# A routed expert kernel: x gathered into the crossed layout by four indirect DMAs a tile

## What was changed

Tiles 0 and 1 are gathered into two buffers, one behind the other, and both are turned on TensorE. From tile 2 on, x is seen in DRAM as rows of 128 elements (quarters), and four indirect DMAs fetch each tile right into `x_crossed`; ScalarE no longer crosses x. The four quarter numbers of each slot are made once, by four small matmuls and one VectorE instruction. The gather of tile t+2 waits until `turn_x` of tile t+1 has read `x_crossed`, and stands in GpSimd's program ahead of the scatter of tile t. The numbering of the contraction changes to go with this: w1 and w2 are loaded with (p c) in place of (c p), the transposes read `x_crossed` and `h_crossed` with a stride, and h is saved as plain runs. Crossing h is issued in two halves, one ahead of the copy of the second lot's w1 and one behind it; the copy of the second lot's w2 is shared by VectorE and ScalarE. The last h is transposed only when both halves are saved.

```diff
 HQ = FF // PARTS
+CROSSED = 16 * PARTS
 EARLY = 2
...
             nc.vector.tensor_copy(c.own_k[:], own_k)
+            nc.vector.tensor_copy(c.own_part[:], own_b)
             ts(c.batch_sel[:], c.lane_row[:, 0:BATCH], own_b, None, ALU.is_equal)
...
     x_rows = const.x_rows.rearrange("b s q d -> (b s q) d")
+    x_quarters = const.x_rows.rearrange("b s q (to n) -> (b s q to) n", to=PARTS)
     out_rows = out.rearrange("b q d -> (b q) d")
-    w1_v = w1.rearrange("e (c p) f -> e p c f", p=P)
-    w2_v = w2.rearrange("e (c p) d -> e p c d", p=P)
+    w1_v = w1.rearrange("e (p c) f -> e p c f", p=P)
+    w2_v = w2.rearrange("e (p c) d -> e p c d", p=P)
...
     src_now, dst_now, dst_last = sb("src_now", [P, 1], I32), sb("dst_now", [P, 1], I32), sb("dst_last", [P, 1], I32)
-    xg, xgT = const.early_x[:, 0, :], sb("xgT", [P, DC, P])
+    first_x, xgT = [const.early_x[:, j, :] for j in range(2)], sb("xgT", [P, DC, P])
+    four_slots, src_f = y.rearrange("p (of q) -> p of q", of=PARTS), sb("src_f", [P, SLOTS])
+    quarter_i, quarter_now = sb("quarter_i", [P, SLOTS, PARTS], I32), sb("quarter_now", [P, PARTS], I32)
     lanes_done = in_lane[:].rearrange("p t q -> p (t q)").bitcast(F32)
...
     x_crossed = lanes_done[:, FF:FF + D].rearrange("p (of q) -> p of q", of=PARTS)
-    x_by_part = xg.rearrange("p (c to a) -> p to c a", to=PARTS, a=SUB)
-    h_by_part = h.rearrange("p (to c a) -> p c to a", to=PARTS, a=SUB)
...
     def pool_program(pool):
+        def gather_first(j, rows, done):
+            nc.gpsimd.indirect_dma_start(out=first_x[j], out_offset=None, in_=x_rows,
+                                         in_offset=bass.IndirectOffsetOnAxis(ap=rows[:, 0:1], axis=0)).then_inc(done, 16)
+
         def gather(t):
-
-            nc.gpsimd.tensor_copy(src_now[:], src_i[:, bass.ds(t, 1)])
+            nc.gpsimd.tensor_copy(quarter_now[:], quarter_i[:, bass.ds(t, 1), :].rearrange("p t of -> p (t of)"))
             pool.drain()
-            fetch(src_now)
-
-        def fetch(rows):
-            nc.gpsimd.indirect_dma_start(out=xg[:], out_offset=None, in_=x_rows,
-                                         in_offset=bass.IndirectOffsetOnAxis(ap=rows[:, 0:1], axis=0)).then_inc(gathered, 16)
+            for of in range(PARTS):
+                nc.gpsimd.indirect_dma_start(out=x_crossed[:, of, :], out_offset=None, in_=x_quarters,
+                                             in_offset=bass.IndirectOffsetOnAxis(ap=quarter_now[:, of:of + 1], axis=0)).then_inc(x_crossed_in, 16)
...
         pool.wait_ge(src_saved, 1)
-        fetch(src_i)
+        gather_first(0, src_i, gathered)
+        nc.gpsimd.tensor_copy(src_now[:], src_i[:, 1:2])
+        pool.drain()
+        gather_first(1, src_now, gathered_second)
         early_scatter(0)
         pool.wait_ge(table_saved, 1)
-        for t in (1, 2, 3):
-            if t == 1:
-                pool.wait_ge(xT_full, 1)
-            else:
-                pool.wait_ge(x_crossed_in, 16 * PARTS * (t - 1))
-            gather(t)
-            if t == 2:
-                early_scatter(1)
+        pool.wait_ge(quarters_saved, 1)
+        gather(2)
+        early_scatter(1)
         scatter(0, first=True)
...
             with pool.If(t + 2 < count):
-                pool.wait_ge(x_crossed_in, 16 * PARTS * (t + 2))
-                gather(t + 3)
+                pool.wait_ge(xT_saved_b, t + 2)
+                gather(t + 2)
                 scatter(t)
...
         pool.wait_ge(scattered, 16 * count)
-        pool.wait_ge(gathered, 16 * count + 16)
         pool.wait_ge(early_out, 16 * EARLY)
...
             if not first:
-                act.wait_ge(h_crossed_in, 16 * PARTS * t)
-            nc.scalar.activation(h_by_part[:, 0:FC // 2], h_ps[:, 0, :].rearrange("p (c to a) -> p c to a", to=PARTS, a=SUB),
-                                 ACT.Relu).then_inc(h_saved_a, 1)
-
-        def save_last_h(t):
-            act.wait_ge(h_full, 2 * t + 1)
-            act.wait_ge(h_crossed_in, 16 * PARTS * t)
+                act.wait_ge(h_crossed_in, CROSSED * t)
             nc.scalar.activation(h[:, 0:HALF], h_ps[:, 0, :], ACT.Relu).then_inc(h_saved_a, 1)
-
-        def cross_h(t, first=False):
-            act.wait_ge(h_saved_a, t + 1)
-            act.wait_ge(h_saved_b, t + 1)
-            if not first:
-                act.wait_ge(h_turned, t)
-            for to in range(PARTS):
-                act.dma_start(h_crossed[to * SUB:(to + 1) * SUB], h[:, to * HQ:(to + 1) * HQ]).then_inc(h_crossed_in, 16)
...
-        def cross_x(t, first=False):
-            act.wait_ge(gathered, 16 * (t + 1))
-            if not first:
-                act.wait_ge(x_turned, t - 1)
-            for to in range(PARTS):
-                act.dma_start(x_crossed[to * SUB:(to + 1) * SUB], x_by_part[:, to]).then_inc(x_crossed_in, 16)
+        def cross_h(t, half, first=False):
+            if half == 0:
+                act.wait_ge(h_saved_a, t + 1)
+                if not first:
+                    act.wait_ge(h_turned, t)
+            else:
+                act.wait_ge(h_saved_b, t + 1)
+            for to in range(half * PARTS // 2, (half + 1) * PARTS // 2):
+                act.dma_start(h_crossed[to * SUB:(to + 1) * SUB], h[:, to * HQ:(to + 1) * HQ]).then_inc(h_crossed_in, 16)
...
+        def copy_second2(t, first=False):
+            expert = second_of(act, t)
+            act.wait_ge(w_ready, expert + 1)
+            if first:
+                act.wait_ge(early_y_full, EARLY)
+            else:
+                act.wait_ge(y_done, t)
+            nc.scalar.activation(second2[:, W2COLS // 2:W2COLS], wbuf[:, bass.ds(weights_at(expert) + W1COLS + W2COLS // 2, W2COLS // 2)],
+                                 ACT.Copy).then_inc(second2_ready_b, 1)
+
         act.wait_ge(plan_ready, 1)
-        last = tile_count(act, less=1)
+        prior = tile_count(act, less=2)
         copy_second1(0, first=True)
         save_x(0)
-        cross_x(1, first=True)
         save_h(0, first=True)
+        cross_h(0, 0, first=True)
         copy_second1(1)
-        cross_h(0, first=True)
+        save_x(1)
+        cross_h(0, 1)
+        copy_second2(0, first=True)
         with act.Fori(1, SLOTS) as t:
-            with act.If(t < last):
-                cross_x(t + 1)
+            with act.If(t < prior):
                 save_h(t)
+                cross_h(t, 0)
                 copy_second1(t + 1)
-                cross_h(t)
-        save_last_h(last)
-        expert = second_of(act, last)
-        act.wait_ge(y_done, last)
-        nc.scalar.activation(second2[:, W2COLS // 2:W2COLS], wbuf[:, bass.ds(weights_at(expert) + W1COLS + W2COLS // 2, W2COLS // 2)],
-                             ACT.Copy).then_inc(second2_last, 1)
+                cross_h(t, 1)
+                copy_second2(t)
+        last = tile_count(act, less=1)
+        save_h(prior)
+        cross_h(prior, 0)
+        copy_second1(last)
+        cross_h(prior, 1)
+        copy_second2(prior)
+        save_h(last)
+        copy_second2(last)
         save_last_hT()
...
-        def transpose_first_x():
-            pe.wait_ge(gathered, 16)
+        def every(rows, c, n):
+            return rows.rearrange("p (j c) -> p j c", c=n)[:, :, c]
+
+        def transpose_x(t):
+            pe.wait_ge(gathered_second if t else gathered, 16)
             for c in range(DC):
-                last = nc.tensor.transpose(xT_ps[c // 2][:, c % 2 * P:(c % 2 + 1) * P], xg[:, c * P:(c + 1) * P], ident[:])
+                last = nc.tensor.transpose(xT_ps[c // 2][:, c % 2 * P:(c % 2 + 1) * P], every(first_x[t], c, DC), ident[:])
             last.then_inc(xT_full, 1)
-        def layer1(t, expert, first=0, end=2 * DC, first_tile=False):
+        def layer1(t, expert, first=0, end=2 * DC, crossed=True, first_tile=False):
             if first == 0:
...
                 pe.wait_ge(second1_ready, t + 1)
-                if first_tile:
-                    pe.wait_ge(xT_saved_a, 1)
-                    pe.wait_ge(xT_saved_b, 1)
-                else:
-                    pe.wait_ge(x_turned, t)
+                if not crossed:
+                    pe.wait_ge(xT_saved_a, t + 1)
+                pe.wait_ge(xT_saved_b, t + 1)
+                if not first_tile:
                     pe.wait_ge(h_saved_a, t)
...
             pe.wait_ge(h_saved_a, t + 1)
+            pe.wait_ge(h_saved_b, t + 1)
+            for c in range(FC):
+                last = nc.tensor.transpose(hT_ps[:, c // 4, (c % 4) * P:(c % 4 + 1) * P], every(h, c, FC), ident[:])
+                if c % 4 == 3:
+                    last.then_inc(hT_full, 1)
+
+        def layer2(t, expert):
+            pe.wait_ge(second2_ready_a, t + 1)
+            pe.wait_ge(h_turned, t + 1)
             for c in range(FC):
                 if c == FC // 2:
-                    pe.wait_ge(h_saved_b, t + 1)
-                last = nc.tensor.transpose(hT_ps[:, c // 4, (c % 4) * P:(c % 4 + 1) * P], h[:, c * P:(c + 1) * P], ident[:])
```

(81 more changed lines are left out.)

## The computation

```python
def _attn_ref(q, k, v):                     # q, k, v: (4, 8, 1152, 64)
    q_pool = q.reshape(B, H, S // 2, 2, D).mean(axis=3)
    scores = D ** -0.5 * np.matmul(q_pool, k.transpose(0, 1, 3, 2))
    attn = softmax(scores)                  # rows of 1152
    return np.matmul(attn, v)               # (4, 8, 576, 64)

def _moe_ref(x, w_gate, w_local, w1, w2):   # x: (4, 576, 512), 8 experts
    logits = np.einsum('bsd,de->bse', x, w_gate)
    local_gate = sigmoid(x @ w_local)
    for b in range(B):
        for s in range(S):
            fresh_e = int(np.argmax(logits[b, s]))
            e = fresh_e if s == 0 or local_gate[b, s] < 0.5 else prev_e
            prev_e = e
            p = softmax(logits[b, s])
            h = np.maximum(x[b, s] @ w1[e], 0.0)     # w1[e]: (512, 1024)
            out[b, s] = p[e] * (h @ w2[e])           # w2[e]: (1024, 512)
```

## Baseline

| what | value |
|---|---|
| time, median of 3 (lowest to highest) | 806.77 us (806.41 to 807.71) |
| the profiled execution: time / span | 809.22 us / 807.4 us |
| TensorE (PE) busy | 780.7 us, 97% of the span |
| VectorE (DVE) / ScalarE (ACT) / GpSimd (POOL) busy | 488.2 / 423.0 / 362.2 us |
| mean granted TensorE clock | 0.992 of full speed |
| queue q10 (DMAs issued by ScalarE) | 45984 packets, 14.56 MB |
| queue q1 (DMAs issued by SyncE) | 48643 packets, 88.85 MB |
| queue q0 (indirect DMAs of GpSimd) | 3568 packets, 10.23 MB |

### One profiled run, no edit

The page is one execution under the profiler, slowest core; times in us unless marked ns, Lnnn a source line. Parts: engine busy times, 40 slices in busy tenths (PEclk is TensorE's granted clock), DMA queues, the critical chain, the costliest instruction groups (busy, mean ns, idle before and its releaser), DMA issues.

```text
span 807.4 us, 14341 instructions
## 1 busy us (share of the span) xinstructions
PE 780.7 (97%) x5115; PEld 508.5 (63%) x5116; DVE 488.2 (60%) x646; ACT 423.0 (52%) x841; POOL 362.2 (45%) x357
## 2 busy tenths in 40 slices
PE   7999999999999999999999999986999999999997
PEld 6787887887877877877878876732323333333333
DVE  5785766765765776866876764813443545455452
ACT  4776766766765765765865863124224232333221
POOL 4975665666666666666666712012122221122121
PEclk9999999999999999999999999997999999999999
DMA  6543243253153152253564002977986889853420
GB/s 236 176 135 94 82 154 97 75 161 98 66 163 103 60 162 78 100 162 96 171 177 123 17 12 57 369 263 168 252 255 149 250 234 268 214 117 86 98 65 21
DMA packets 98246, 114.33 MB, mean 142 GB/s; under 512 B 62398, under 2 KB 71632, under 8 KB 98195
## 3 DMA queue, kind: packets, MB, share of 16 engines
q1 hardware_dynamic: 48643, 88.85, 34.9%
q10 hardware_dynamic: 45984, 14.56, 9.1%
q0 software_dynamic: 3568, 10.23, 4.1%
HBM read 90.78 MB, written 9.99 MB: 125 GB/s over the span
## 4 chain that ended last, share of the span: by engine, by line
PE 89%; DMA 5%; DVE 2%; issue 2%; ACT 1%; ACTq 1%; DVEq 0%; POOL 0%; SPq 0%; POOLq 0%
PE psum L599 16%; PE psum L638 16%; PE psum L669 14%; PE psum L1521 12%; PE psum L1501 12%; PE psum L626 4%; DMA wbuf<-in_w 3%; PE psum L705 2%; PE psum L653 2%; PE psum L687 2%; PE psum L673 2%; PE psum L1422 1%; PE psum L1431 1%; DMA in_lane<-early_x 1%; PE psum L1535 1%
## 5 line engine op out<-in xcount | busy, mean ns | idle before, releaser
L984 DVE TENSOR_REDUCE negmax<-psum 128x1 f32<-128x1152 f32 x144 | 195.4, 1358 | 65.1 <-PE psum L599 46.8
L599 PE MATMUL psum<-kstack,qstack 128*128 128x384 f32 x756 | 165.3, 354 | 0.2
L638 PE MATMUL psum<-ident,probs 128*128 128x128 f32 x1152 | 159.5, 274 | 0.7 <-ACT pT L770 0.4
L770 ACT ACTIVATE pT<-psum 128x512 f32<-128x512 f32 x192 | 114.6, 597 | 55.8 <-PE psum L638 55.4
L638 PEld LDWEIGHTS psum<-ident,probs 128*128 128x128 f32 x1152 | 134.0, 140 | 14.1 <-issue 6.2
L1501 PE MATMUL psum<-wbuf,xgT 128*64 x288 | 128.4, 599 | 14.1 <-DVE xgT L1719 9.9
L1503 PE MATMUL psum<-second,xgT 128*64 128x512 f32 x288 | 128.5, 599 | 0.0
L599 PEld LDWEIGHTS psum<-kstack,qstack 128*128 128x128 f32 x756 | 127.8, 190 | 0.7 <-ACT probs L778 0.7
L778 ACT ACTIVATE probs<-psum,negmax 128x768 f32<-128x768 f32 x128 | 115.6, 903 | 17.1 <-DVE negmax L984 16.7
L1521 PE MATMUL psum<-wbuf,shared 128*64 x272 | 119.6, 592 | 0.6 <-DVE shared L1725 0.6
L1523 PE MATMUL psum<-second,shared 128*64 128x512 f32 x272 | 119.6, 592 | 0.0
(11 more groups left out here) (270 smaller groups left out, 994.8 us busy)
## 6 DMA issues: line engine op xcount, KB each, us to landing
wbuf<-in_w SPq DMA_DIRECT2D x64, 512.0 KB, 5.6
qraw<-in_q_t SPq DMA_DIRECT2D x31, 576.0 KB, 4.0
kraw<-in_k_t SPq DMA_DIRECT2D x30, 576.0 KB, 3.9
vraw<-in_v_t SPq DMA_DIRECT2D x16, 576.0 KB, 4.1
in_lane<-shared ACTq DMA_DIRECT2D x68, 128.0 KB
in_lane<-early_x ACTq DMA_DIRECT2D x68, 64.0 KB, 3.1
x_rows<-x_out SPq DMA_DIRECT2D x32, 128.0 KB, 2.2
second<-in_w SPq DMA_DIRECT2D x8, 512.0 KB, 6.1
```

What stands on the lines that cost most here:

```text
L599: last = nc.tensor.matmul(dst[:, third, 0:THIRD], qstack[p % 2][:, part, tile_cols(side, i)], kstack[p % 2][:, side, third * THIRD:(third ...
L638: last = nc.tensor.transpose(dst[:, i * P:(i + 1) * P], probs[side][:, i, c * P:(c + 1) * P], ident[:])
L770: nc.scalar.activation(pT[:, c, :], bank(f, c), ACT.Copy).then_inc(bank_free(f, c), 1)
L984: nc.vector.tensor_reduce(negmax[:, p % 2, col:col + 1], slot(f, i)[:, :, 0:THIRD], AX.XY, ALU.max, negate=True).then_inc(max_ready, 1)
```

## Timing with the edit

The kernel now needs 2.9% more time.

The changed kernel took 830.95 us (median of 4, 825.12 to 833.26) beside 806.59 us for the kernel before: a ratio of 1.029, with a 95% interval of 1.023 to 1.035. It is 24.4 us slower, and outside the range forecast.

What follows compares the result with a forecast made beforehand. The prediction took TensorE to bound the expert loop, with GpSimd's gather series as the new limit that just fits. From 806.8 us, less 8 for tile 1, plus 1 for the last tile and 2 for misses: 801.8 us, range 797 to 810.

Steps and rivals of the forecast that it cites:

- TensorE sets the time of the loop: In the expert loop TensorE was taken as the limit, about 7 us a layer of a tile, without gaps once started.
- Tile 1 starts at 544.7: Ahead of the loop: layer 1 of tile 1 was to start near 544.7, not 552.77, gaining 8 us in all.
- h's crossing: At tile 1: the crossing of h may land a microsecond or two late while the weights stream in.
- The last tile loses 1 us: At the end: the last transposes wait for both halves of h, costing about 1 us.
- The gathers' series: In the loop, from saving y to x's transpose: 13.6 us against 14 us of two layers, so it just fits.
- the copy and drain between scatter and gathers: In the loop on GpSimd, behind the scatter and ahead of the four gathers: counted at 1 us.
- the landing of the gathers: In the loop, from the end of the gathers' issue to their data's landing: counted at 3.5 us.
- Such a miss: In the loop while weights stream in: about a microsecond missed in two tiles, 2 us in all.
- The strongest way to slower: In the loop: GpSimd's chain 1 us too long in each of 16 tiles, 816 us; chance of slower 0.20.
- Dropping x's crossings: On the DMA engines: fewer crossings unload them and may pay back the 2 us missed in the loop.

## Review

### Why the prediction was wrong

The forecast was 801.8 us, 5 us faster; the kernel took 830.95 us, 24.4 us slower.

**The main cause.** From tile 3 on, the four gathers stand in GpSimd's program behind the scatter of an earlier tile, with a drain between them that ends only 0.8 us after the scatter has landed. Saving y, scatter, drain, gathers, landing and transpose are one series, 18.2 us in the first crowded tile, and TensorE has 13.7 us of layers to hide it behind. Two edits show it: one puts the four gathers ahead of the scatter, the other has VectorE copy the row numbers, so that GpSimd's loop needs no drain. Alone and together, as ratios to the kernel before:

| | gathers behind the scatter | gathers ahead of it |
|---|---|---|
| drains kept | 1.029 (the change) | 1.004 |
| no drain in the loop | 1.006 | 0.989 |

With the order alone mended the kernel took 809.6 us, with the drains alone gone 812.2 us, and with both 797.6 us. Neither edit changes how x is gathered, so four indirect gathers straight into the crossed layout are not themselves the loss: with both edits they beat the kernel before by 1.1%.

**Step by step.**

1. *TensorE sets the time of the loop at about 7 us a layer, without gaps.* Right for a layer (6.9 us). The kernel before did have 4.7 us of waits in the loop, though; with both edits it is about 2 us, and the kernel is 10 us faster than the one before.
2. *Tile 1 starts at 544.7 instead of 552.8; 8 us gained.* Right in kind, too large. Layer 1 of tile 1 started at 543.7. But from the first matmul of tile 0 to the first layer 2 the gain is 5.6 us, because h's crossing landed 3.3 us late, where 1 to 2 us were allowed for, and the clock fell in that wait (0.83 granted from 552 to 562; four pairs of matmuls at about 1.06 us). In the six other kernels measured, which don't change how h is crossed, this wait was 1.7 to 3.1 us.
3. *The last tile loses 1 us.* Right: 1.3 us.
4. *The gathers' series takes 13.6 us and just fits behind two layers; about 1 us missed in two tiles, 2 us lost.* This step failed. The term mis-sized in every tile is the copy and drain between scatter and gathers, put at 1 us. It took 2.5 us in quiet stretches and up to 5.8 while weights stream. The 1 us came from gathers with no indirect DMA pending ahead of their drain, but the trace of the kernel before also has the other case. There, while weights stream, a scatter stands right behind a gather, and in the last tiles a gather right behind a scatter:

```profile
604.47 1.01 POOL L1281 DMA_INDIRECT out<-shared,dst_now  x1 [4.13 <-issue]
...
753.28 1.50 POOL L1281 DMA_INDIRECT out<-shared,dst_now  x1 [0.96 <-issue]
754.78 0.20 POOL L1261 COPY src_now<-src_i 128x1 int32 x1
757.33 0.99 POOL L1266 DMA_INDIRECT early_x<-x_rows,src_now  x1 [2.35 <-issue]
```

With 2.5 us in place of 1 the forecast's own sum is 15.1 us (an estimate from rows of the kernel before), too long for two layers in every tile. The second term that varied is the landing of the gathers: 3.5 us were counted, 1.6 is what it took in quiet stretches, and 1.6 to 6.0 ahead of the long waits. Ahead of three of the six long waits the drain was the longer of these two terms (copy and drain 5.3 to 5.8 us), ahead of the other three the landing (4.6 to 6.0, with 2.4 to 3.0 for copy and drain). The rest of the series was near: 4.8 us for four gathers against 4.3 (each costs 1.25 us, its own 0.95 and 0.30 between), 1.5 for the scatter's own copy and drain against 1.2. The 13.6 us is what the kernel does in quiet stretches (13.7), but by luck: there the drain's excess is made up for by the short landing. The case that decides is the crowded one, and there one late tile also delays the next (behind the first long wait, y was saved 4.2 us late).
5. *Such a miss costs its own length.* It costs more. The loop became 29.7 us longer; 18.2 of these are added waits and 11.4 are matmuls at 1.06 us instead of 0.59 behind a wait; in the changed kernel every wait of 3.3 us or more was followed by four to seven slow ones. The length of a wait alone doesn't tell it: with the gathers ahead and drains kept, waits up to 2.6 us left no slow matmul, but with one gather of four a wait of 2.2 us had five behind it and one of 3.3 us none.
6. *The strongest way to slower: the series 1 us too long in 16 tiles, 816 us.* The right place, but priced by the wrong tiles: waits of 1.5 to 4.5 us in six crowded ones, and 0.3 us or nothing in the quiet ones.
7. *Dropping x's crossings unloads the DMA engines.* The packets went (45984 to 10080 on that queue), but that never came near paying for the wait. With the stream of later weights left out, drain and order unchanged, the kernel took 806.5 us beside 805.1 for the kernel before: the crowd makes the series too long, by the landing of scatter and gathers, both in the series.

**How far each part goes.** The drain's wait and the gathers' landing overlap: with only the drain between them gone the kernel took 814.1 us, and its gathers landed 7.1 us after their issue, not 3.3. The late landing doesn't need the scatter's packets: with the gathers put ahead and the drains kept, four gathers issued after the last scatter had landed still took 6.8 us to land among the weights, and 2.5 us in a quiet stretch. What part of the crowd delays them (bytes, packets or the order in which the queues are served) is not shown.

### What to carry to other kernels

Count a drain behind an indirect DMA as the whole landing of that DMA, at its crowded duration, and take its price from a row of the trace where one really is pending; the kernel before had such rows. When a transfer that feeds the bottleneck shares an engine's program with one that only stores results, put the feeding one first and let another engine prepare its indices; here either of the two mended alone took off over 2%, and only both together made the change pay. A series that fits by a few tenths of a microsecond on average rows has to be added up again with the rows of its busiest stretch.

### What the runs showed of the hardware

- The drain on GpSimd behind the scatter let the next issue start 0.7 to 0.8 us after the scatter's landing in all fifteen tiles of the changed kernel, with landings from 2.7 to 6.1 us. With nothing pending, the end of the copy and the issue were 0.8 to 1.3 us apart. Four indirect gathers issued with no drain between them followed each other every 1.25 us, without waiting for one another. The last of the four landed 1.6 us behind the end of its issue in quiet stretches, and up to 6.0 us behind it while weights streamed.
- A numbers copy on GpSimd right behind an indirect DMA ran at once (0.2 us); only the drain waited. The copy on VectorE that takes its place lasted about 0.15 us.
- VectorE's transposes of 32x32 blocks read with a stride of 4 or 8 elements at about the old speed: a median of 1.15 us against 1.27 before for x, 2.12 against 2.07 us for h.
